# Attention's placements and key projection reordered, the first weight set's lower halves moved to VectorE, layer two's first tokens signalled apart

### What is the reference?

```python
def phi(x):
    proj = np.einsum('bhsd,df->bhsf', x, w_phi)
    proj = proj - np.max(np.abs(proj), axis=-1, keepdims=True)
    return np.concatenate([np.exp(proj), np.exp(-proj)], axis=-1)
q_p, k_p = phi(q), phi(k)                       # B=8, H=8, S=576, head 64, 128 features
kv = np.einsum('bhsf,bhsd->bhfd', k_p, v)
z = np.sum(k_p, axis=2)
num = np.einsum('bhsf,bhfd->bhsd', q_p, kv)
den = np.einsum('bhsf,bhf->bhs', q_p, z)[..., None] + 1e-06
x = num / den                                   # 4608 tokens of 512

# layer one: logits = x @ w_gate + modality_bias[modality_id]; layer two: without the bias
e_idx = np.argmax(logits, axis=1)               # 8 experts, F=1024
h = np.maximum(x[mask] @ w1[e], 0.0)
out[mask] = gate_w[mask, None] * (h @ w2[e])
# layer two multiplies also by sigmoid(x @ w_output_gate) of the chosen expert
```

### What does the change do?

Attention: PE does `project_k(i)` ahead of `shared_tile(i - 1)`; GpSimd's placements wait for the numerator (`s_num`) and no longer for `s_kvs`; the four weight pieces are queued one a turn; `w_phi` is loaded on SyncE's queue, and ScalarE's first activation reads a zeroed tile. Closing turn: the lower halves of the first set are made by VectorE, and the first gather is issued earlier. Between the layers: the first tile's lower half of layer two has a semaphore of its own (`s_x2`), `rank2` of group 9 runs between the halves of tile 43's first product, `locate2` goes ahead of that tile's relu, and group 10 is placed before group 9.

```diff
@@ -239,7 +239,7 @@
 
         s_msel, s_zset, s_zero = sem("s_msel"), sem("s_zset"), sem("s_zero")
         s_const, s_const1, s_wphi = sem("s_const"), sem("s_const1"), sem("s_wphi")
-        s_wg, s_misc, s_k0, s_q0 = sem("s_wg"), sem("s_misc"), sem("s_k0"), sem("s_q0")
+        s_wg, s_misc, s_k0, s_q0, s_warm = (sem(n) for n in ("s_wg", "s_misc", "s_k0", "s_q0", "s_warm"))
         s_load = [sem(f"s_load{n}") for n in range(3)]
         s_xst = [sem(f"s_xst{n}") for n in range(NXO)]
         s_raw = [sem(f"s_raw{n}") for n in range(PPS)]
@@ -275,11 +275,12 @@
             sem(n) for n in ("s_osel", "s_ex2", "s_oh2", "s_rank2", "s_read2", "s_idx2"))
         s_row, s_tab, s_plan = sem("s_row"), sem("s_tab"), sem("s_plan")
         s_bin = [sem(f"s_bin{n}") for n in range(2)]
-        s_binp, s_binq, s_pick, s_rows, s_soon = (sem(n) for n in ("s_binp", "s_binq", "s_pick", "s_rows", "s_soon"))
+        s_binp, s_binq, s_pick, s_rows, s_soon, s_idx3 = (
+            sem(n) for n in ("s_binp", "s_binq", "s_pick", "s_rows", "s_soon", "s_idx3"))
         s_xlast = [sem(f"s_xlast{n}") for n in range(NXO)]
         s_lgc = sem("s_lgc")
 
-        s_tx, s_xh, s_xl = sem("s_tx"), sem("s_xh"), sem("s_xl")
+        s_tx, s_xh, s_xl, s_x2 = sem("s_tx"), sem("s_xh"), sem("s_xl"), sem("s_x2")
         s_ha, s_hb, s_ra, s_rb = sem("s_ha"), sem("s_hb"), sem("s_ra"), sem("s_rb")
         s_th, s_hh, s_hl = sem("s_th"), sem("s_hh"), sem("s_hl")
         s_y = sem("s_y")
@@ -346,6 +347,9 @@
                     done = s_load[r] if i or dst is vs else s_k0 if dst is ks else s_q0
                     for h_ in range(2):
                         eng.dma_start(d_[:, h_, :, 0:DH], main[:, h_]).then_inc(done, 16)
+                    if i == 0 and dst is qs:
+                        for half in range(2):
+                            eng.dma_start(wphi[half * DH:(half + 1) * DH, :], w_phi).then_inc(s_wphi, 16)
                 for src, dst in ((k, ks), (q, qs), (v, vs)) if i else ((v, vs),):
                     tail = vs[r][:, 8, 0:DH] if dst is vs else tl[r][:, 0 if dst is ks else 1, :]
                     for t in range(2):
@@ -375,8 +379,9 @@
                     eng.wait_ge(s_pick, 1)
                     eng.load(first_reg, first[0][0:1, 0:1])
                     e = eng.snap(first_reg)
-                    for n in range(PPS):
-                        raw_load(eng, 0, e, n, s_first[n])
+                n = i - (PICK * PPB + 3)
+                if 0 <= n < PPS:
+                    raw_load(eng, 0, e, n, s_first[n])
                 if i >= 2:
                     store_x(i - 2)
             store_x(PAIRS - 2)
@@ -445,12 +450,6 @@
                 eng.wait_ge(s_first[i], 16)
                 eng.dma_start(wts[:, 0, 0, i * PIECE:(i + 1) * PIECE], raw[:, i, :]).then_inc(s_high[i], 16)
 
-            def low(i):
-                eng.wait_ge(s_high[i], 16)
-                hi = wts[:, 0, 0, i * PIECE:(i + 1) * PIECE]
-                lo = wts[:, 0, 1, i * PIECE:(i + 1) * PIECE]
-                eng.tensor_tensor(lo, raw[:, i, :], hi.bitcast(f32), ALU.subtract).then_inc(s_low[i], 1)
-
             def split_v(i):
 
                 r = i % 3
@@ -544,7 +543,10 @@
             def place_tile(u):
 
                 g = u // G
-                eng.wait_ge(s_idx2, g + 1)
+                if g < GROUPS - 1:
+                    eng.wait_ge(s_idx2, g + 1)
+                else:
+                    eng.wait_ge(s_idx3, 1)
                 eng.indirect_dma_start(bins[1], bass.IndirectOffsetOnAxis(ap=idx2[:, u:u + 1], axis=0),
                                        pair2[:, u, :], None, bounds_check=E * CAP - 1, oob_is_err=False
                                        ).then_inc(s_binq if g < PICK2 else s_bin[1], 16)
@@ -585,6 +587,8 @@
 
             for i in range(PAIRS):
                 split_v(i)
+                if i == PAIRS - 1:
+                    first_rows(0)
                 if i == PPB - 1:
                     bias_table()
                 if i % PPB == 1 and i > PPB:
@@ -593,26 +597,20 @@
                     one_hot(i // PPB - 1)
                 if i % PPB == 3 and i > PPB:
                     locate_early(i // PPB - 1)
-                if i == PAIRS - 1:
-                    low(0)
                 b, part = i // PPB - 2, (PARTS if i < PAIRS - PPB else LAST_PARTS)[i % PPB]
                 if b >= 0 and part:
-                    eng.wait_ge(s_kvs, i)
+                    eng.wait_ge(s_num, i)
                     place_batch(b, part)
                 if i == PAIRS - 2:
-                    eng.wait_ge(s_kvs, i)
+                    eng.wait_ge(s_num, i)
                     soon_ids()
                 low_shared(i)
                 if i % PPB == 1 and i > PPB:
                     mark_best(i // PPB - 1)
                 if 0 <= i - (PAIRS - PPS) < PPS:
                     high_start(i - (PAIRS - PPS))
-                if i == PAIRS - 1:
-                    first_rows(0)
             for t in range(1, SOON):
                 first_rows(t)
-            low(PPS - 2)
-            low(PPS - 1)
             place_batch(B - 2)
             place_batch(B - 1)
 
@@ -659,7 +657,7 @@
             for t in range(TILES):
                 if t <= SURE:
                     store_y(t)
-                if t < SURE + G and t >= G + 1:
+                if G + 1 <= t <= SURE + G:
                     place_tile(t - G - 1)
                 if XG + 3 <= t + XG + 3 < TILES:
                     ids(t + XG + 3)
@@ -674,11 +672,11 @@
                     eng.wait_ge(s_soon, 16 * 2 * SOON)
                 if t + XG < TILES + SOON:
                     gather(t + XG)
-                if t > SURE:
+                if SURE < t < TILES - 1:
                     store_y(t)
-            place_tile(SURE - 1)
-            for g in range(SURE // G, GROUPS):
-                place_group(g)
+            place_group(GROUPS - 1)
+            place_group(GROUPS - 2)
+            store_y(TILES - 1)
             eng.wait_ge(s_row, 2)
             eng.wait_ge(s_bin[1], 16 * (TILES - G * PICK2))
             for r, value in enumerate(stored_before(NY, TILES)):
@@ -779,8 +777,8 @@
                     eng.wait_ge(s_gate, b)
                 eng.activation(exl[:, :, :], dif[:, :, :], ACT.Exp).then_inc(s_ex1, 1)
 
-            for r in range(2):
-                eng.dma_start(wphi[r * DH:(r + 1) * DH, :], w_phi).then_inc(s_wphi, 16)
+            eng.wait_ge(s_warm, 1)
+            eng.activation(kvt[:, 0:2], mt[0:VW, :], ACT.Copy)
             for a, src in enumerate((k, q)):
                 for h in range(2):
                     eng.dma_start(tl[0][h * TAIL:(h + 1) * TAIL, a, :], src[0, h, MAIN * P:S, :]).then_inc(s_q0, 16)
@@ -788,7 +786,6 @@
             eng.wait_ge(s_set, 1)
             eng.dma_start(msel[0:DH, :, VW:XW], w_gate1.rearrange("(h d) e -> d h e", h=H)).then_inc(s_wg, 16)
             eng.wait_ge(s_const, 16)
-            eng.activation(kvt[:, 0:VW], c_("ident")[0:VW, 0:VW], ACT.Copy)
             evict_xk(0)
             evict_xq(0)
             for h in range(H):
@@ -1114,6 +1111,8 @@
                 eng.tensor_scalar(soon[L][:, :], t_key[:, 0:SOON], c_("lane"), None, ALU.add).then_inc(s_rows, 1)
 
             for i in range(PAIRS + 1):
+                if i == 0:
+                    eng.memset(mt[:, :], 0.0).then_inc(s_warm, 1)
                 if i % PPB == 2 and i > PPB:
                     best_rank(i // PPB - 1)
                 if i < PAIRS:
@@ -1124,7 +1123,8 @@
                     shift_q(i)
                     low_k(i, 0)
                 else:
-                    low_set(1)
+                    for n in range(PPS - 1):
+                        low_set(n)
                     low_x(0)
                 if i % PPB == 1 and i > PPB:
                     best_logit(i // PPB - 1)
@@ -1317,7 +1317,8 @@
                 step(eng.tensor_scalar(eo[:, :], eo[:, :], 1.0, None, ALU.add))
                 step(eng.tensor_tensor(sm, sm, eo[:, :], ALU.mult))
                 last = min(G, TILES - G * g)
-                eng.reciprocal(pair2[:, G * g:G * g + last, 1].bitcast(f32), sm[:, 0:last]).then_inc(s_idx2, 1)
+                eng.reciprocal(pair2[:, G * g:G * g + last, 1].bitcast(f32), sm[:, 0:last]
+                               ).then_inc(s_idx2 if g < GROUPS - 1 else s_idx3, 1)
 
             def split(n, turns):
 
@@ -1355,6 +1356,7 @@
                 eng.tensor_copy(lg2[:, t % G, :], b_l[:, 0:2 * E]).then_inc(s_lgc, 1)
 
             choose(B - 1)
+            low_set(PPS - 1)
             turns, use = {}, {}
             for n in range(2 * TILES + 3):
                 L, t = place_of(n)
@@ -1373,6 +1375,8 @@
                         rows(1)
                     with eng.Else():
                         eng.sem_inc(s_r, steps - begun)
+                if n == TILES:
+                    locate2(GROUPS - 2)
                 if now and sure(n):
                     relu_half(n)
                     if n == TILES + 2:
@@ -1382,8 +1386,6 @@
```

(24 more changed lines are left out.)

### What does the profiler show before the change?

One profiled execution on the slowest core, in us unless ns is written; L12 is line 12 of the kernel. 1 busy time (PEld: TensorE's weight loads), 2 busy tenths in 40 slices (PEclk: granted clock), 3 DMA queues, 4 the chain that ended last, 5 costly groups with the idle time before them and its releaser, 6 DMA issues. The chain is left out here.

```text
span 1491.2 us, 35051 instructions
## 1 busy us (share of the span) xinstructions
PE 1425.3 (96%) x10894; PEld 1225.0 (82%) x10894; DVE 772.6 (52%) x1408; ACT 585.3 (39%) x1026; POOL 534.6 (36%) x576
## 2 busy tenths in 40 slices
PE   7999999997899999999999999779999999999996
PEld 6999999996788888888888887658888888888884
DVE  4888888885775333244433234545323454344341
ACT  5788778875523212132411222413212233223220
POOL 3444554444852223323322333343222333223221
PEclk9999999998999999999999999989999999999998
DMA  6444444448334121133332122333311442242210
GB/s 137 117 109 108 99 105 91 102 100 236 109 134 175 32 44 44 36 93 87 96 97 37 44 39 91 93 124 111 100 44 40 151 158 98 97 159 95 98 42 27
DMA packets 180854, 141.65 MB, mean 95 GB/s; under 512 B 131131, under 2 KB 149947, under 8 KB 180160
## 3 DMA queue, kind: packets, MB, share of 16 engines
q1 hardware_dynamic: 156816, 92.36, 21.6%
q0 software_dynamic: 19936, 46.42, 11.1%
q10 hardware_dynamic: 3920, 0.40, 0.2%
HBM read 105.92 MB, written 32.67 MB: 93 GB/s over the span
## 5 line engine op out<-in xcount | busy, mean ns | idle before, releaser
L1700 PE MATMUL bank<-wts,xh 128*128 (+1 forms) x640 | 258.0, 403 | 7.6 <-issue 6.0
L858 ACT ACTIVATE hh<-bank 128x512 fp32r<-128x512 f32 x160 | 86.9, 595 | 446.0 <-PE bank L1742 445.9
L1712 PE MATMUL bank<-wts,hh 128*128 (+1 forms) x640 | 258.6, 404 | 2.4 <-DVE hl L1349 2.1
L1702 PE MATMUL bank<-wts,xl 128*128 (+1 forms) x640 | 251.8, 393 | 0.0
L1714 PE MATMUL bank<-wts,hl 128*128 (+1 forms) x640 | 251.2, 392 | 0.0
L1701 PE MATMUL bank<-wts,xh 128*128 (+1 forms) x640 | 251.0, 392 | 0.0
L1713 PE MATMUL bank<-wts,hh 128*128 (+1 forms) x640 | 250.2, 391 | 0.0
L1342 DVE TENSOR_SCALAR ys<-bank,pair 128x512 f32<-128x512 f32 x80 | 60.0, 750 | 287.6 <-PE bank L1714 287.6
L645 POOL DMA_INDIRECT x_tokens<-ys,pair x43 | 43.8, 1019 | 344.6 <-DVE ys L1342 327.5
L1336 DVE TENSOR_SCALAR hid<-bank 128x512 f32<-128x512 f32 x80 | 55.1, 689 | 203.6 <-PE bank L1702 202.7
L645 POOL DMA_INDIRECT out<-ys,pair x43 | 43.7, 1017 | 319.7 <-DVE ys L1342 300.3
(11 more groups left out here) (290 smaller groups left out, 2511.5 us busy)
## 6 DMA issues: line engine op xcount, KB each, us to landing
raw<-in_moe_w SPq DMA_DIRECT2D x52, 1024.0 KB, 6.4
ks<-in_k SPq DMA_DIRECT2D x64, 128.0 KB, 3.3
qs<-in_q SPq DMA_DIRECT2D x64, 128.0 KB, 3.1
vs<-in_v SPq DMA_DIRECT2D x64, 128.0 KB
x_tokens<-xo SPq DMA_DIRECT2D x32, 256.0 KB, 3.4
wts<-raw POOLq DMA_DIRECT2D x4, 1024.0 KB, 5.4
xin<-x_tokens,pair POOLq DMA_INDIRECT x86, 4.8
bins<-pair,idx POOLq DMA_INDIRECT x83, 4.7
```

The source lines that it names most:

```text
L858: eng.activation(hh[:, half * 4:half * 4 + 4, :].rearrange("p a n -> p (a n)"), src[:, :], ACT.Copy).then_inc(s_hh, 1)
L1700: eng.matmul(dst[:, :], xh[:, c, :], wh, start=c == 0, stop=False)
L1702: last = eng.matmul(dst[:, :], xl[:, c, :], wh, start=False, stop=c == DC - 1)
L1712: eng.matmul(b_y[:, :], hh[:, c, :], wh, start=c == 0, stop=False)
```

### How fast was the old version?

| | us |
|---|---|
| median of 3 runs | 1503.23 |
| lowest, highest | 1500.59, 1503.45 |
| the profiled execution, its time | 1493.04 |
| the profiled execution, its span | 1491.2 |

### What did the forecast say?

TensorE, busy 96% of the span, was taken to bound the kernel; 11 + 1 + 3 - 1 + 1 = 15 us off 1503.2 gave 1488, predicted as 1488.5 us, with 1481 to 1497 for 8 in 10.

### Did it help?

The edit saved 2.3% of the run time.

The changed kernel took 1467.33 us (median of 4 runs, 1464.96 to 1469.32), the kernel before 1502.75 us (1500.59 to 1503.45): a ratio of 0.9766, 95% interval 0.9747 to 0.9785, or 35 us less. The forecast was 1488.5 us with 1481 to 1497; the way was right, the size less than half of what was measured.

A forecast was written before the change was run, and what follows sets the result against it.

The forecast's parts named there:

- The swap meets a TensorE that hardly waits there: 1 us gained.: Attention: swapping key projection and shared tile meets a TensorE that hardly waits there, so 1 us gained in all.
- The placements as a risk only: Attention: placements behind the numerator may delay GpSimd's key share, 0.8 us in some 20 turns, costing 16 us; slower 0.04.
- the surest gain: Attention's end: one weight piece a turn brings loads in time, saving 9.6 us of wait and 1.5 us of slow clock: 11 us.
- Between the layers, 3 us: Layer boundary: row lists and gather behind the 10.9 us wait come about 2 us earlier; the 5.5 us wait gives 1 us.
- the step that the wait of 5.5 us ahead of layer two's first product hardly shrinks: Between the layers: tile 43 also waits for the hidden banks' semaphore, still raised in order by VectorE; 1 us gained.
- The start and the closing turn: Start: two more SyncE issues ahead of pair 1, 1 us lost; closing turn: earlier first gather, less VectorE's added halves, 1 us gained.

### Why was the prediction wrong in size?

**The main cause of the measured outcome.** Two reorderings inside attention carry most of the 35 us; one was priced at 1 us and the other had no gain in the sum. First, GpSimd's indirect DMAs that write tokens' places (the placements) no longer run beside TensorE's numerator, a burst of 72 short matmuls: with that alone, in the kernel before, the time fell by 0.95%, 14 us (1489.5 us beside 1504.2 for the kernel before, timed beside it), the turns with two placements went from 12.3 to 12.9 us to 11.5, and TensorE's waits inside the numerator (11.2 us in 28 pieces) vanished. Putting the placements back into the changed kernel cost 0.62%, 9 us. Second, the key projection ahead of the shared tile alone took 0.90%, 13 us, off (1490.3 us): an ordinary turn fell from 11.5 to 11.2 us, and half of the numerator's waits went as well (5.4 us in 14 pieces were left). The two overlap there. In traces attention as a whole is 26 us shorter than in the kernel before with a masked number (373.7 to 347.6 us), some 2 of them from the weight pieces. The order between the layers is worth 0.33%, 5 us; the weight pieces one a turn nothing alone and 0.15% beside the placements, which is not clear of noise.

**"The swap meets a TensorE that hardly waits there: 1 us gained."** This step failed, by a factor of about ten: the swap of key projection and shared tile alone gave 11.6 us in the trace and 13 by the ratio, 9 of them as 0.3 us in each turn. TensorE's matmul rows of the trace of before show no such wait (busy 324 of 326 us from 20 to 346 us). The rows of its weight loads list 8.2 us in 30 waits for the evicted kvs and 6.3 us in 23 waits for the shifted queries. A matmul row hides them: in one turn of the kernel with the placements alone moved, the weight load at 120.95 us has waited 0.26 us for kvs, while the matmuls before it are drawn to 120.94 us, with a modelled end, and the next start at 120.96. The Trainium skill, page "Perfetto Trace Analysis", section "Identifying the Most-Contended Engine", says that matmul busy time is not a good measure of how near TensorE is to its limit, and to take the busy share of weight loads and the arithmetic done instead. This case agrees: over 20 to 360 us the matmuls were busy for 329 of 340 us, a stall of 9.6 us included, and the weight loads for 302.

**The placements as a risk only.** The forecast saw them solely as something that may delay GpSimd's share of the key's lower halves, the way to a slower end. That delay hardly came: with the placements alone moved, every turn up to the last few took 11.5 us, and TensorE waited once, 1.2 us, for that share. The gain, 14 us, had no row in the trace of before, whose turns with placements took 11.5 us too. The sum so left out its largest term. What could have warned was the table of times: the profiled execution took 1493.0 us, the timed ones 1500.6 us and more, so at least 7.6 us of the timed runs were not in the trace that the sum was built on. The forecast took its stalls from the trace and its starting point from the median. Nothing said where the missing time lay, so this gain could not have been priced from that trace.

**The weight pieces, "the surest gain", 11 us.** The 9.6 us wait and the clock of 0.51 behind it were in the trace of before, and are not in that of the changed kernel. But another trace of the same order of work (the kernel before with only a masking of loaded numbers added, 1502.1 us) waited 1.6 us for a pair's loads in that stretch, and one piece a turn alone gave a ratio of 1.0006 (0.9988 to 1.0024). So the largest term of the sum priced a wait of one execution, and this step failed too: 11 us were counted, 0 measured alone and 2 with the placements moved, neither clear of noise. That this term was too large by some 10 us and the swap's too small by as much is luck for the forecast; without the first error it would have said about 1498.

**Between the layers, 3 us.** The direction held, and so did the step that the wait of 5.5 us ahead of layer two's first product hardly shrinks (5.4 after). Two things were missed. VectorE now chooses the experts of a group ahead of splitting weights, and TensorE's wait of 2.9 us for the rank of the ninth group went. And GpSimd, which now places group 10 before group 9, was free when the row lists came. The timeline of GpSimd in the kernel before, then in the changed one, from the first id read to the first gather:

```profile
993.40 0.98 POOL L627 DMA_INDIRECT pair<-bins,rowi  x1 [1.88 <-issue]
...
1000.34 0.94 POOL L638 DMA_INDIRECT xin<-x_tokens,pair  x1 [3.44 <-DMA pair<-bins,rowi]
```

```profile
966.92 0.99 POOL L625 DMA_INDIRECT pair<-bins,rowi  x1 [8.19 <-DVE rowi L1208]
...
970.74 0.95 POOL L636 DMA_INDIRECT xin<-x_tokens,pair  x1 [0.30 <-issue]
```

Counted from layer two's first product, the row lists are ready 1.8 us sooner, GpSimd starts 2.0 us sooner after them because it has no placements to finish, and the first gather follows the first id read after 3.8 us instead of 6.9: together 6.9 us, and the fourth tile's transposes come 6.8 us sooner. But the 6.9 us between read and gather belong to that one execution, as the 9.6 us load wait does. With a number masked, the kernel before has the same placements just ahead of its reads and needs 3.8 us too:

```profile
1001.55 0.98 POOL L627 DMA_INDIRECT pair<-bins,rowi  x1 [1.88 <-DVE rowi L1208]
...
1005.37 0.95 POOL L638 DMA_INDIRECT xin<-x_tokens,pair  x1 [0.31 <-issue]
```

So reads behind placements are not slower as such. Beside this run and counted the same way, the part of the change that lies between the layers, put in alone, brings the row lists 3.1 us sooner, the first gather 3.6 us and the fourth tile's transposes 9.3 us; what the other 5.7 us between gather and transposes were is not shown. Timed, that part gave 5 us (2 to 8), so the 3 us of the forecast are not ruled out.

**The start and the closing turn.** Counted as 1 us lost and 1 us gained. The start took 0.7 us longer in the changed kernel's profiled execution (27.6 us to the first `spread_kv` instead of 26.9). But in the six other traces with the old start it took 26.9 to 28.1 us, so no loss is shown. From the last `spread_kv` to the second tile's first product 16.35 us became 16.09: the gather's wait of 3.0 us turned into a wait of 2.6 us for x's lower half, as named. In the trace this gained 0.3 us. Neither was tried alone.

**What stays open.** Why TensorE stands behind GpSimd's indirect DMAs is not settled. The profile names no releaser for these waits, and a single one in a numerator brought none in the kernel before, in five turns of five. TensorE issues 144 instructions in the numerator's 2.90 us, and the same placements beside the sparser matmuls that follow cost nothing, which suits a supply of instructions that runs short; this is argued, not shown. The Trainium skill, page "Runtime: NRT & Kernel Launch", section "Instruction fetch mechanics", has each sequencer fetch its instructions by a DMA queue of its own in blocks of 16 KiB, mostly hidden. The profile's queue of instructions (121 packets, 1.98 MB) fits the size, and no run here ties the waits to it. Two turns speak against it: over 108.9 to 114.5 us and over 169.0 to 174.2 us of the masked kernel's trace, with two such waits each, that queue moved no packet. Open is also why the one profiled execution of before, with its placements at the same places, had none of them, and why it alone had the 9.6 us wait. The gain of the placements is measured all the same, by the timed runs.

### What carries over to other kernels?

Before pricing a wait from a trace, hold the profiled execution's time against the timed ones: where it lies outside them, the trace lacks something, and a second trace is worth more than a finer sum. On a tightly pipelined TensorE read the waits of the weight loads too; 0.25 us in each of 30 turns is 8 us. And where GpSimd issues several indirect DMAs in a row, try them beside long matmuls and not beside a burst of short ones.

### What was not expected of the hardware?

Two GpSimd indirect DMAs of one column of indices in a row, each 1.0 us on GpSimd, stretched a burst of 72 short matmuls from 2.9 us to between 3.9 and 4.5 (TensorE stood for 0.59 and 0.40 us in one turn, and for 1.08 us at a stretch in a turn with three), without any dependence between the two. A single one in the same burst cost nothing in five turns of five, and neither did two beside matmuls of 256 columns. And the same order of work had two faces (apart from the masking of loaded numbers in the second): one execution of 1493 us with a load wait of 9.6 us and undisturbed numerators, and one of 1504.8 us with a load wait of 1.6 us and 11.2 us of waits in the numerators.
